# The mask's per-row threshold in an attention kernel: VectorE or ScalarE

**Profiler page.** The page is one execution under the profiler, slowest core; times in us unless marked ns, Lnnn a source line. Parts: engine busy times, 40 slices in busy tenths (PEclk is TensorE's granted clock), DMA queues, the critical chain, the costliest instruction groups (busy, mean ns, idle before and its releaser), DMA issues.

```text
span 1252.0 us, 25340 instructions
## 1 busy us (share of the span) xinstructions
PE 1171.4 (94%) x8624; PEld 1125.2 (90%) x8624; DVE 799.9 (64%) x1947; ACT 527.6 (42%) x1201; POOL 369.3 (30%) x431
## 2 busy tenths in 40 slices
PE   5898888888888899999999999799999999999998
PEld 5787777777778799999899999799999999999998
DVE  5999989999997855555455556874434343443432
ACT  5888878878874433333233333221211212112121
POOL 4776666666678700000000004960000000000000
PEclk9999999999999999999899999899999999999999
DMA  6524423424314300000000001320000000000000
GB/s 144 121 61 87 86 59 85 86 58 95 74 34 142 93 1 1 1 1 1 3 1 1 1 1 51 115 71 1 20 7 14 20 1 21 3 18 20 1 19 20
DMA packets 88740, 51.32 MB, mean 41 GB/s; under 512 B 59696, under 2 KB 76080, under 8 KB 88624
## 3 DMA queue, kind: packets, MB, share of 16 engines
q1 hardware_dynamic: 88624, 49.82, 16.5%
HBM read 30.93 MB, written 4.72 MB: 28 GB/s over the span
## 4 chain that ended last, share of the span: by engine, by line
PE 69%; DVE 19%; issue 8%; ACT 2%; POOL 1%; DMA 1%; SPq 0%; DVEq 0%; POOLq 0%; ACTq 0%
PE ps_y L1009 29%; PE ps_h L992 29%; DVE prob L803 7%; PE ps_pt L950 3%; PE ps_scores L937 3%; PE ps_o L969 2%; DVE g_lo L843 2%; DVE pt_second L793 2%; DVE g_hi L840 2%; DVE pt_first L793 1%; ACT mid L667 1%; DVE act_out L830 1%; PE ps_out L1021 1%; DVE mid L827 1%; DVE thresh L786 1%
## 5 line engine op out<-in xcount | busy, mean ns | idle before, releaser
L1009 PE MATMUL ps_y<-g_hi,w_late 128*128 128x288 f32 x1536 | 336.5, 296 | 11.1 <-DVE g_lo L843 11.0
L992 PE MATMUL ps_h<-x_halves,w_late 128*128 128x288 f32 x2304 | 338.9, 295 | 4.3 <-DVE mid L827 4.3
L992 PEld LDWEIGHTS ps_h<-x_halves,w_late 128*128 128x128 f32 x2304 | 317.6, 188 | 4.7 <-issue 4.7
L1009 PEld LDWEIGHTS ps_y<-g_hi,w_late 128*128 128x128 f32 x1536 | 256.5, 188 | 14.5 <-DVE g_lo L843 14.5
L1009 PE MATMUL ps_y<-g_lo,w_late 128*128 128x288 f32 x768 | 226.5, 295 | 0.0
L670 ACT ACTIVATE act_out<-ps_h 128x288 f32<-128x288 f32 x128 | 52.6, 411 | 318.3 <-PE ps_h L992 318.3
L840 DVE CAST g_hi<-act_out 128x288 fp32r<-128x288 f32 x256 | 99.3, 388 | 98.6 <-PE ps_y L1009 93.2
L834 DVE TENSOR_TENSOR act_out<-ps_h,act_out 128x288 f32<-128x288 f32 x128 | 58.5, 457 | 144.8 <-ACT act_out L670 144.8
L843 DVE TENSOR_TENSOR g_lo<-act_out,g_hi 128x288 fp32r<-128x288 f32 x256 | 139.6, 545 | 8.9
L1009 PEld LDWEIGHTS ps_y<-g_lo,w_late 128*128 128x128 f32 x768 | 144.7, 188 | 0.0
L937 PE MATMUL ps_scores<-k_stack,q_stack 128*128 128x288 f32 x640 | 120.4, 316 | 22.2 <-DVE prob L803 20.0
(11 more groups left out here) (73 smaller groups left out, 1822.3 us busy)
## 6 DMA issues: line engine op xcount, KB each, us to landing
k_stack<-k_stack SPq DMA_DIRECT2D x64, 144.0 KB, 2.4
w_raw<-in_moe_w_in_dram SPq DMA_DIRECT2D x24, 256.0 KB, 2.9
w_raw<-in_moe_w_out_dram SPq DMA_DIRECT2D x24, 256.0 KB, 3.1
o_swap<-o_parts SPq DMA_DIRECT2D x32, 144.0 KB, 2.4
out_dram<-out_rows_sb SPq DMA_DIRECT2D x24, 192.0 KB, 2.1
qk_raw<-in_q_dram SPq DMA_DIRECT2D x15, 288.0 KB, 3.8
qk_raw<-in_k_dram SPq DMA_DIRECT2D x15, 288.0 KB, 4.9
v_raw<-in_v_dram SPq DMA_DIRECT2D x32, 128.0 KB, 2.4
```

The lines of the kernel that those rows point to most:

```text
L992: last = nc.tensor.matmul(ps_h[:, c % 2, 0:TOK], w_in_block(w, c, kt), x_halves[:, xslot, x, kt, :], start=kt == 0 and (w, x) == (0, 0), s ...
L1009: last = nc.tensor.matmul(ps_y[:, j, 0:TOK], w_out_block(w, c, j), (g_hi, g_lo)[g][:, c % 2, :], start=c == 0 and (w, g) == (0, 0), stop=c ...
```

**Old kernel.**

- time, median of 3 runs: 1253.54 us (1252.81 to 1258.71)
- profiled execution, its span: 1252.0 us
- granted TensorE clock, mean: 0.993
- TensorE matmuls busy: 1171.4 us (94%)
- VectorE busy: 799.9 us (64%)
- ScalarE busy: 527.6 us (42%)
- stretch 240 to 300 us: VectorE, TensorE, ScalarE busy: 55.91, 51.72, 47.93 us of 60
- stretch 385 to 1252 us: TensorE, VectorE, ScalarE busy: 839.98, 447.28, 225.91 us of 867
- 60 to 360 us: ScalarE waits for the transposes (two groups): 49.4 us in 67 waits
- 60 to 360 us: TensorE's score matmuls wait for the mask: 14.3 us in 28 waits

**Task.**

```python
scores = scale * np.matmul(q, k.transpose(0, 1, 3, 2))
thresh = np.max(scores, axis=-1, keepdims=True) - tau
scores = np.where(scores >= thresh, scores, -1000000000.0)
scores = scores - np.max(scores, axis=-1, keepdims=True)
attn = np.exp(scores)
attn = attn / (np.sum(attn, axis=-1, keepdims=True) + 1e-09)
attn_out = np.matmul(attn, v)
# x: attn_out as (2304, 512)
h = x @ w_in
g = np.where(h >= 1, h, np.where(h <= -1, 0.0, (h + 1) ** 2 / 4))
x = g @ w_out
h = x @ w2_in
out = (h - np.tanh(h)) @ w2_out
```

**Modification.** The threshold, max - tau, is written per row as -(neg_max + tau_eff) by VectorE before, and as -neg_max + neg_tau by ScalarE after, where neg_tau is -tau_eff, made once at the start by one more VectorE operation. On ScalarE it stands behind the exponential of the same tile. It also waits until the mask of four tiles before has read its column, as two engines now share it. The mask is as before.

```diff
+        neg_tau = sb(ctx, "neg_tau", [P, 1])
...
+            def threshold(b, i):
+                n = TPP * PPB * b + i
+                at = slice(i % 4, i % 4 + 1)
+                act.wait_ge(max_done, n + 1)
+                if not (isinstance(n, int) and n < 4):
+                    act.wait_ge(mask_done, n - 3)
+                nc.scalar.activation(thresh[:, at], neg_max[:, at], ACT.Identity,
+                                     bias=neg_tau[:, 0:1], scale=-1.0).then_inc(thresh_done, 1)
...
-            act.wait_ge(tau_steps, 3)
+            act.wait_ge(tau_steps, 4)
...
-                (TILE_LAG, NTILE, exponent),
+                (TILE_LAG, NTILE, exponent), (TILE_LAG, NTILE, threshold),
...
-            dve.wait_ge(tau_steps, 3)
+            dve.wait_ge(tau_steps, 2)
+            nc.vector.tensor_scalar(neg_tau[:], tau_eff[:], -1.0, 1.0, ALU.mult,
+                                    ALU.mult).then_inc(tau_steps, 1)
+            dve.wait_ge(tau_steps, 4)
...
-            def threshold(b, i):
-                n = TPP * PPB * b + i
-                at = slice(i % 4, i % 4 + 1)
-                dve.wait_ge(max_done, n + 1)
-                nc.vector.tensor_scalar(thresh[:, at], neg_max[:, at], tau_eff[:, 0:1], -1.0,
-                                        ALU.add, ALU.mult).then_inc(thresh_done, 1)
...
-                (TILE_LAG, NTILE, threshold), (TILE_LAG + 1, NTILE, guard_sum),
+                (TILE_LAG + 1, NTILE, guard_sum),
```

**Predicted.** The prediction took VectorE, almost never idle, to bound the attention part and TensorE the work after it. ScalarE's added 5 us less VectorE's regained 2.9 us made plus 2 us: 1255.5 us, between 1248 and 1264.

**Outcome.** The kernel now needs 0.61% more time.

The changed kernel takes 1262.5 us (median, 1260.6 to 1265.2) against 1255.1 us (1252.4 to 1258.7), a ratio of 1.0061 with a 95% interval of 1.0044 to 1.0077. So the loss is 4 to 7 us.

The account below looks back on a forecast made before the run.

Parts of the forecast that it names:

- What VectorE gets back: Attention part, VectorE: removing 144 one-column threshold operations gives back about 0.02 us a tile, 2.9 us in all.
- What the activation costs: ScalarE, one small activation behind each exponential: some 0.1 us, upper bound 0.21 us, 0.13 us used in the sum.
- Where it costs: Attention steps where ScalarE also splits V or Q and K and copies an output group: delay passed on, 5 us.
- The mask doesn't wait for the new place: Attention part, VectorE's mask: no wait for ScalarE's threshold, as the exponential ends most of a microsecond before it.
- The sum: Whole kernel: net effect of VectorE's gain and ScalarE's added work, plus 2 us, giving 1255.5 us.
- The way to the other side: Attention part: guard follows mask at once, ScalarE's slack takes all; 0.13 us on about 130 tiles saved; faster, chance 0.09.

Follow-up runs that it names:

- the last timeline: VectorE and TensorE in the changed kernel with V's high halves at lags 13 and 14 and the guard and reciprocal moved later on VectorE; 1257.7 us, ratio 1.0014.

**Why the prediction was right, and which of its terms was off.**

It forecast 1255.5 us, 2 us more than the kernel before, in a range of 1248 to 1264, with 0.69 on a change within 0.5% and 0.22 on slower by more. The measured 1262.5 us lies in the range, close to its end. The ratio of 1.0061 (1.0044 to 1.0077) falls in the part that had 0.22, a second measurement of 1.0048 just inside the other; the direction was right and the size, 4 to 7 us, was two to four times the forecast. The main cause of the outcome: ScalarE's new activation takes 0.18 us, and in two of nine tiles ScalarE has no room for it. With the operation put on ScalarE as unread extra work, the threshold left on VectorE, the kernel took 1261.8 us against 1254.9 us; with it at three tiles of nine only, the distances between masks were the same as with it at all nine (sum 22.94 us for nine tiles against 22.61 before), and at the other six tiles it changed nothing (22.61).

- **What VectorE gets back, "0.02 us a tile, not the 0.13 us that the slot seems to hold."** Right in kind, and still too much. Between the reading of the mask's accumulated row sum and the guard, the small addition to that sum, VectorE waits 0.11 to 0.12 us, in which the threshold ran for nothing. With no threshold on any engine the kernel took 1253.9 us, a ratio of 1.0002 (0.9990 to 1.0013), and the distances between masks stayed. With the threshold left on VectorE but moved out of that slot, every distance of 2.38 us between masks grew to 2.50, and the time to 1262.6 us from 1254.9. The forecast gain of 2.9 us was no gain.
- **What the activation costs, "some 0.1 us to 0.21", and 0.13 us in the sum.** It was 0.18 us to the next start. The Trainium skill, in "ScalarE: Activation LUTs", section "Rules for kernel authors", budgets about 0.3 us for an activation; the trace agrees with 0.30 us as the duration, but what it displaces is the distance between starts, 0.18 us.
- **Where it costs, "two or three such steps in each of the 16 head pairs", 16 x 2.5 x 0.13 = 5 us.** Two, around the high halves of V, with 0.18 and 0.16 us by the medians of one trace; the sum of the nine distances grew by 0.32 us, and 16 x 0.32 = 5.1 us. That the product was right is luck: fewer steps and a dearer one cancelled. The rest of the work fell into ScalarE's waits, as said. With ScalarE's high halves of V spread over two steps the changed kernel took 1253.7 us, level with the kernel before.
- **The mask doesn't wait for the new place, since the exponential ends most of a microsecond before it.** The runs agree: with no engine waiting for the activation the loss was the same.
- **The sum, plus 2 us.** It should have been plus 5 from these terms; what was off is the gain of 2.9 us that was taken from it. A term was missing besides: in both traces of the changed kernel one place in the attention part was 1.1 to 1.4 us longer, while TensorE's granted clock was 1.2 GHz for 3.4 us near 262 us. Neither trace of the kernel before has it, and why it comes is open. What lies over that is in the MLP part, where it isn't shown to be the change's: the time behind the last mask was 875.8 us in the first trace of the changed kernel and 870.5 in the second, 870.3 and 873.4 in two of the kernel before.
- **The way to the other side, 1237 us.** It needed a guard that follows the mask at once. It doesn't, in any trace here where it stands behind the mask. When the order on VectorE was changed so that nothing waited there, the reciprocal standing between maximum and mask, the distances went up from 2.38 to 2.44 us: the circle of two score buffers (mask, scores, maximum, reciprocal, mask) then takes 2.42 us, and without the reciprocal it would still take about 2.35. That this circle bounds the kernel is argued from the trace, as no run had a third buffer.

**What to carry to other kernels.**

A small operation that stands between two dependent operations of one engine may sit in their wait and cost nothing; look at the distance between starts with and without it before paying another engine for it. The price on the other engine is set in its fullest steps and not by its mean busy share: ScalarE was busy four fifths of the time in the attention part (243.9 of 300 us), 96 of 144 operations were free, and the 48 around one burst of work cost all. A step can also have two holds at once: in one of the nine, taking away ScalarE's 0.1 us brought out another 0.1 us of TensorE's. Where work repeats every few tiles, compare traces by the distance between tiles at each position, which here came back to 0.01 us where whole runs differ by 5 us, and look at the steps that the medians leave out by themselves.

**What the hardware showed that was not expected.**

- A one-column activation lasts 0.30 us and holds up the next by 0.18 us; a one-column operation of VectorE with a per-row operand lasts 0.21 us and holds up the next by 0.12 us, the reciprocal of a column 0.15 and 0.07 us.
- On VectorE the operation that needs a mask's accumulated sum starts 0.11 to 0.12 us after the accumulator read, where an operation that doesn't need it starts at once (204.84 us for both in the last timeline).
- A VectorE addition took 0.46 us in three traces and 1.58 to 1.62 us in eleven, when a subtraction of GpSimd's started within 0.01 us of it; the starts shown were the same for both outcomes. The long one put 1.1 us on the kernel.
- In the attention part TensorE's granted clock fell to 1.2 GHz for 3.4 us or more near 262 us in seven of fourteen traces, the same seven in which the last mask starts at 385 us or later. It cost 1.1 to 2.1 us there.
